# Dense stage: VectorE's program reordered, its output sums taken bank by bank, and the sums of g moved from GpSimd to VectorE

## What was changed

VectorE runs combine, right behind take_g of the same step, and split_lo of the step before follows both. The seven sums of collect are taken in the last step of a group instead of in the first of the next: three ahead of take_g, four behind split_lo, each behind a signal for the bank it reads (m_done) instead of one for all. ScalarE's split_g stands behind split_y and gate_y from group 1 on, and its copy of a half bank at the end of the step. GpSimd keeps the gathers, which are asked for at step 0 of a group instead of step 2.

```diff
@@ -1579,8 +1579,8 @@
             (S4, W22, 3, 0))
 PLAIN = ((G11, 0, 0, 0), (G21, 1, 0, 0), (G12, 0, 2, 2), (G22, 1, 2, 2))
 POSTS = 7
-RING_Y = 6
-BANK_FREE = (2, 3, 6, 7)
+BANKS = 3
+BANK_FREE = (1, 3, 6, 7)
 
 
 def dense(nc, w_out, id_sb, y_dram, w_hi, w_lo, w_at, free_at, pos_i, gate, out):
@@ -1651,6 +1651,7 @@
         glo_done = sem("glo_done")
         g_used = sem("g_used")
         m1_copied = sem("m1_copied")
+        m_done = sem("m_done")
         post_step = sem("post_step")
         o_stored = sem("o_stored")
         block = ctx.enter_context(nc.Block())
@@ -1771,6 +1772,8 @@
                         op = nc.tensor.matmul(m_ps[:, bank, side, :], rows, cols[:, w, :],
                                               start=m == 0 and side == 0 and h == 0, stop=m == KP - 1 and h == 2,
                                               skip_group_check=True)
+                    if m == KP - 1 and side == 1:
+                        op.then_inc(m_done, 1)
                 op.then_inc(g_used, 1)
 
             turn_y(0, 0)
@@ -1862,11 +1865,11 @@
 
             def copy_m1(g):
 
-                act.wait_ge(g_used, (g + 1) * KP)
+                act.wait_ge(m_done, BANKS * (g - 1) + 1)
                 if g == GROUPS - 1:
 
                     act.wait_ge(o_stored, 16 * g)
-                nc.scalar.activation(o_sb[:, 1, 0:HALF_D], m_ps[:, 0, 0, :], ACT.Identity).then_inc(m1_copied, 1)
+                nc.scalar.activation(o_sb[:, 1, HALF_D:D], m_ps[:, 0, 0, :], ACT.Identity).then_inc(m1_copied, 1)
 
             act.wait_ge(bias_set, 1)
             for m in range(EARLY):
@@ -1879,13 +1882,9 @@
             split_g(0)
             for step in range(LAST_PAIR):
                 g, m = pair_of(step)
-                if m == 0 and g == 1:
-                    evac_first()
-                elif m == 0 and g > 1:
-                    copy_m1(g - 1)
                 if step + 2 < LAST_PAIR:
                     read_h(step + 2)
-                if step + 1 < LAST_PAIR:
+                if g == 0 and step + 1 < KP:
                     split_g(step + 1)
                 if step + EARLY < KP:
                     split_w(step + EARLY)
@@ -1898,7 +1897,13 @@
                         gate_y(g + 1)
                     if m >= KP - DEPTH - 2 and m < KP - DEPTH:
                         split_y(g + 1, m - (KP - DEPTH - 2))
-            copy_m1(GROUPS - 1)
+                if KP <= step + 1 < LAST_PAIR:
+                    split_g(step + 1)
+                if m == KP - 1:
+                    if g == 0:
+                        evac_first()
+                    else:
+                        copy_m1(g)
 
         @block.gpsimd
         def _(pool):
@@ -1913,18 +1918,6 @@
                     t = g * GT + i
                     pool.indirect_dma_start(y_sb[:, i, :], None, y_dram, bass.IndirectOffsetOnAxis(
                         pos_i[:, t:t + 1], 0)).then_inc(gathered[g % 2], 16)
-
-            def combine(step):
-                g = g_raw[step % 2]
-                done = 2 * KP + 3 * (step - KP)
-
-                pool.wait_ge(g_done, step + 1)
-                nc.gpsimd.tensor_tensor(g[:, S1, :], g[:, G21, :], g[:, G22, :], ALU.add).then_inc(sum_step, 1)
-                nc.gpsimd.tensor_tensor(g[:, S3, :], g[:, G11, :], g[:, G21, :], ALU.subtract).then_inc(sum_step, 1)
-                pool.wait_ge(sum_step, done + 1)
-                nc.gpsimd.tensor_tensor(g[:, S2, :], g[:, S1, :], g[:, G11, :], ALU.subtract).then_inc(sum_step, 1)
-                pool.wait_ge(sum_step, done + 3)
-                nc.gpsimd.tensor_tensor(g[:, S4, :], g[:, G12, :], g[:, S2, :], ALU.subtract).then_inc(s_done, 1)
 
             def sum_w(m):
                 w = wo_raw[m]
@@ -1944,8 +1937,7 @@
                     gather(1)
             for step in range(KP, LAST_PAIR):
                 g, m = pair_of(step)
-                combine(step)
-                if m == 2 and g + 1 < GROUPS:
+                if m == 0 and g + 1 < GROUPS:
                     gather(g + 1)
 
         @block.vector
@@ -1976,6 +1968,18 @@
                 nc.vector.tensor_tensor(g_raw[r][:, 0:4, :].rearrange("p k t -> p (k t)"), hd_ps[step % DEPTH][:],
                                         curve[r][:], ALU.subtract).then_inc(g_done, 1)
 
+            def combine(step):
+                g = g_raw[step % 2]
+                done = 2 * KP + 3 * (step - KP)
+
+                dve.wait_ge(g_done, step + 1)
+                nc.vector.tensor_tensor(g[:, S1, :], g[:, G21, :], g[:, G22, :], ALU.add).then_inc(sum_step, 1)
+                nc.vector.tensor_tensor(g[:, S3, :], g[:, G11, :], g[:, G21, :], ALU.subtract).then_inc(sum_step, 1)
+                dve.wait_ge(sum_step, done + 1)
+                nc.vector.tensor_tensor(g[:, S2, :], g[:, S1, :], g[:, G11, :], ALU.subtract).then_inc(sum_step, 1)
+                dve.wait_ge(sum_step, done + 3)
+                nc.vector.tensor_tensor(g[:, S4, :], g[:, G12, :], g[:, S2, :], ALU.subtract).then_inc(s_done, 1)
+
             def split_lo(step):
                 r = step % 2
 
@@ -2012,23 +2016,32 @@
                 nc.vector.tensor_tensor(wo_lo[m][:, at, :], wo_raw[m][:, at, :], wo_hi[m][:, at, :].bitcast(F32),
                                         ALU.subtract).then_inc(wo_split, 1)
 
-            def collect(g):
-                first = [o_sb[:, 1, 0:HALF_D], o_sb[:, 1, HALF_D:D], o_sb[:, 0, 0:HALF_D], o_sb[:, 0, HALF_D:D]]
-                o11, o12, o21, o22 = first
+            def collect(g, first):
+                o11, o12, o21, o22 = [o_sb[:, 1, 0:HALF_D], o_sb[:, 1, HALF_D:D], o_sb[:, 0, 0:HALF_D], o_sb[:, 0, HALF_D:D]]
                 done = posts_of(g - 1)
-
-                dve.wait_ge(m1_copied, g)
-                nc.vector.tensor_tensor(o12, m_ps[:, 1, 1, :], o11, ALU.add).then_inc(post_step, 1)
-                dve.wait_ge(post_step, done + 1)
-                nc.vector.tensor_tensor(o11, m_ps[:, 0, 1, :], o11, ALU.add).then_inc(post_step, 1)
-                nc.vector.tensor_tensor(o22, m_ps[:, 1, 0, :], o12, ALU.add).then_inc(post_step, 1)
-                dve.wait_ge(post_step, done + 3)
-                nc.vector.tensor_tensor(o21, m_ps[:, 2, 0, :], o22, ALU.add).then_inc(post_step, 1)
-                nc.vector.tensor_tensor(o12, m_ps[:, 2, 1, :], o12, ALU.add).then_inc(post_step, 1)
-                dve.wait_ge(post_step, done + 4)
-                nc.vector.tensor_tensor(o22, m_ps[:, 2, 1, :], o22, ALU.add).then_inc(post_step, 1)
-                dve.wait_ge(post_step, done + 5)
-                nc.vector.tensor_tensor(o12, m_ps[:, 3, 0, :], o12, ALU.add).then_inc(post_step, 1)
+                banks = BANKS * (g - 1)
+                if first:
+
+                    dve.wait_ge(m1_copied, g)
+                    nc.vector.tensor_tensor(o11, m_ps[:, 0, 1, :], o12, ALU.add).then_inc(post_step, 1)
+
+                    dve.wait_ge(m_done, banks + 2)
+                    dve.wait_ge(post_step, done + 1)
+                    nc.vector.tensor_tensor(o12, m_ps[:, 1, 1, :], o12, ALU.add).then_inc(post_step, 1)
+                    dve.wait_ge(post_step, done + 2)
+                    nc.vector.tensor_tensor(o22, m_ps[:, 1, 0, :], o12, ALU.add).then_inc(post_step, 1)
+                else:
+
+                    dve.wait_ge(m_done, banks + 3)
+                    dve.wait_ge(post_step, done + 3)
+                    nc.vector.tensor_tensor(o21, m_ps[:, 2, 0, :], o22, ALU.add).then_inc(post_step, 1)
+                    nc.vector.tensor_tensor(o12, m_ps[:, 2, 1, :], o12, ALU.add).then_inc(post_step, 1)
+                    dve.wait_ge(post_step, done + 4)
+                    nc.vector.tensor_tensor(o22, m_ps[:, 2, 1, :], o22, ALU.add).then_inc(post_step, 1)
+
+                    dve.wait_ge(g_used, (g + 1) * KP)
+                    dve.wait_ge(post_step, done + 5)
+                    nc.vector.tensor_tensor(o12, m_ps[:, 3, 0, :], o12, ALU.add).then_inc(post_step, 1)
 
             nc.vector.memset(bend_bias[:], BEND_BIAS)
             nc.vector.memset(end_bias[:], -TANH_END).then_inc(bias_set, 1)
@@ -2043,11 +2056,9 @@
             take_g(1)
             for step in range(LAST_PAIR):
                 g, m = pair_of(step)
-                if m == 0 and g > 1:
-                    collect(g - 1)
                 if step + 2 < LAST_PAIR:
                     bend_h(step + 2)
-                if step + 1 < LAST_PAIR:
+                if step + 1 < KP:
                     split_lo(step + 1)
                 if step + EARLY < KP:
                     split_w(step + EARLY)
@@ -2055,11 +2066,18 @@
                     split_t(step + EARLY - KP)
                 if g + 1 < GROUPS and m >= KP - DEPTH - 2 and m < KP - DEPTH:
                     split_y(g + 1, m - (KP - DEPTH - 2))
+                if m == KP - 1 and g > 0:
+                    collect(g, True)
                 if step + 2 < LAST_PAIR:
                     take_g(step + 2)
+                if KP <= step + 2 < LAST_PAIR:
```

(6 more changed lines are left out.)

## The program it belongs to

```python
def _moe2_ref(x, w_in, w_out) -> np.ndarray:
    h = x @ w_in
    g = h - np.tanh(h)
    return (g @ w_out).astype(np.float32)

def reference(**kwargs):
    ...
    attn_out = _attn_ref(**attn_kwargs)
    B, H, S, D = attn_out.shape
    x = np.ascontiguousarray(attn_out.transpose(0, 2, 1, 3)).reshape(B * S, H * D)
    x = _moe_ref(x=x, **moe_kwargs)
    return _moe2_ref(x=x, **moe2_kwargs)
```

## Baseline

| what | us |
|---|---|
| median of three runs (lowest, highest) | 1059.85 (1058.54, 1060.08) |
| the profiled execution: its time, its span | 1059.43, 1057.6 |
| busy in the span: PE, DVE, ACT, POOL | 976.7, 644.9, 585.8, 603.4 |
| busy from 740 to 1040 us: PE, DVE, ACT, POOL | 290.8, 235.5, 185.3, 138.7 |
| last matmul starts its wait-free run, ends | 1047.16, 1049.93 |
| the seven last output sums on DVE, start to end | 1050.37, 1052.71 |

### One profiled run, no edit

The page is one execution under the profiler, slowest core; times in us unless marked ns, Lnnn a source line. Parts: engine busy times, 40 slices in busy tenths (PEclk is TensorE's granted clock), DMA queues, the critical chain, the costliest instruction groups (busy, mean ns, idle before and its releaser), DMA issues. The chain is left out here.

```text
span 1057.6 us, 20502 instructions
## 1 busy us (share of the span) xinstructions
PE 976.7 (92%) x6840; PEld 902.4 (85%) x6841; DVE 644.9 (61%) x1120; ACT 585.8 (55%) x1148; POOL 603.4 (57%) x515
## 2 busy tenths in 40 slices
PE   3899999999998799999999949998999999999995
PEld 2889899899997678888888848898999999999994
DVE  5677777777776851111111127977877778778774
ACT  2677777777776642232222226876666566566652
POOL 1998878888720159579958038053435544454442
PEclk9899999999999899999999979999999999999998
DMA  8767565565742365324441041010100101001000
GB/s 248 193 190 201 172 168 161 170 185 161 255 122 72 134 236 179 120 82 147 142 120 60 23 148 71 1 41 1 42 21 20 41 2 40 21 22 35 7 22 20
DMA packets 55945, 108.32 MB, mean 102 GB/s; under 512 B 17984, under 2 KB 23616, under 8 KB 53568
## 3 DMA queue, kind: packets, MB, share of 16 engines
q1 hardware_dynamic: 49088, 89.93, 29.0%
q0 software_dynamic: 3440, 11.27, 3.3%
q10 hardware_dynamic: 3344, 6.13, 1.7%
HBM read 61.89 MB, written 17.03 MB: 75 GB/s over the span
## 5 line engine op out<-in xcount | busy, mean ns | idle before, releaser
L1735 PE MATMUL hd_ps<-y_hi,w_hi 128*128 128x256 f32 x576 | 163.0, 283 | 9.3 <-DVE y_lo L1992 9.3
L1922 POOL TENSOR_TENSOR g_raw<-g_raw 128x128 f32<-128x128 f32 x64 | 44.2, 691 | 212.9 <-DVE g_raw L1976 212.8
L1735 PE MATMUL hd_ps<-y_hi,w_lo 128*128 128x256 f32 x576 | 161.6, 281 | 0.0
L1735 PE MATMUL hd_ps<-y_lo,w_hi 128*128 128x256 f32 x576 | 161.5, 280 | 0.0
L1771 PE MATMUL m_ps<-wo_hi,g_hi 128*128 128x256 f32 x448 | 129.0, 288 | 6.2 <-DVE g_lo L1985 5.3
L1837 ACT ACTIVATE g_hi<-g_raw 128x896 fp32r<-128x896 f32 x64 | 61.0, 954 | 122.8 <-POOL g_raw L1927 122.8
L1771 PE MATMUL m_ps<-wo_hi,g_lo 128*128 128x256 f32 x448 | 126.9, 283 | 0.0
L1771 PE MATMUL m_ps<-wo_lo,g_hi 128*128 128x256 f32 x448 | 126.6, 282 | 0.0
L1040 DVE TENSOR_REDUCE neg_max<-ps 128x1 f32<-128x576 f32 x144 | 108.0, 750 | 29.6 <-PE ps L586 27.1
L1056 DVE TENSOR_TENSOR pt_lo<-ps,pt_hi 128x512 fp32r<-128x512 f32 x144 | 99.3, 690 | 42.8 <-ACT pt_hi L803 41.0
L803 ACT ACTIVATE pt_hi<-ps 128x512 fp32r<-128x512 f32 x144 | 87.0, 604 | 59.4 <-PE ps L633 58.0
(11 more groups left out here) (262 smaller groups left out, 2663.5 us busy)
## 6 DMA issues: line engine op xcount, KB each, us to landing
k_st<-qk_split SPq DMA_DIRECT2D x64, 288.0 KB, 4.7
raw_qk<-in_qk SPq DMA_DIRECT2D x14, 1152.0 KB, 5.3
w_stage<-in_w SPq DMA_DIRECT2D x28, 512.0 KB, 3.7
q_st<-qk_split SPq DMA_DIRECT2D x60, 144.0 KB, 3.4
y_rows<-y_row ACTq DMA_DIRECT2D x20, 256.0 KB, 2.3
raw_v<-in_v SPq DMA_DIRECT2D x32, 128.0 KB, 2.3
w_stage<-in_w_in SPq DMA_DIRECT2D x8, 512.0 KB, 3.8
wo_raw<-in_w_out SPq DMA_DIRECT2D x8, 512.0 KB, 5.4
```

The lines of the kernel that those rows point to most:

```text
L1735: op = nc.tensor.matmul(hd_ps[step % DEPTH][:, k * G:(k + 1) * G], w[:, c, cols], y[r][:, c % 2, :], start=c == 0 and k == 0 and h == 0, s ...
L1922: nc.gpsimd.tensor_tensor(g[:, S1, :], g[:, G21, :], g[:, G22, :], ALU.add).then_inc(sum_step, 1)
```

## Timing with the edit

New time over old: 1.0126, so slower.

| | before | after |
|---|---|---|
| median of the runs, us | 1059.96 (4 runs, 1058.54 to 1061.18) | 1072.93 (4 runs, 1072.53 to 1074.51) |
| span of the profiled execution, us | 1057.6 | 1071.2 |
| busy, 840 to 940 us: PE, VectorE, GpSimd | 97.6, 77.3, 48.6 | 95.0, 88.8, 6.5 |

The change makes the kernel slower: ratio 1.0126, 95% interval 1.0108 to 1.0143, 13.0 us.

The account below looks back on a forecast made before the run. The prediction took TensorE to set the old pace and a slackless loop of TensorE and VectorE, 2.5 + 2.8 us, to bound the new: 1059.9 + 7 (seven groups) - 1.8 (end) = 1065 us, range 1053 to 1078.

Parts of the forecast that it names:

- the loop that it described: Dense stage: take_g(s+2) waits for down(s), then the sums and split_lo(s+1) precede down(s+1); 2.5 + 2.8 us, no slack.
- TensorE sets the pace before at 5.3 us a step: Middle of the dense stage: 24 upward and 21 downward matmuls, 2.8 and 2.5 us, make a 5.3 us step.
- VectorE has room for four sums of 0.9 to 1.0 us: VectorE's wait before g_lo leaves about 1.3 us free a step; the four sums of g fit, barely.
- The new loop is 2.5 + 2.8 us: Down product 2.5 us, then take_g, sums and split_lo 0.73 + 0.9 + 1.1 with signals, 2.8 us, equal to TensorE's up.
- Collect costs 2.2 us a group: Group's end: collect's first three sums cost about 1.0 us, the last four push the next bend, 1.2 us felt.
- 1.0 was forecast: Net growth per group: collect's 2.2 us less the y_lo wait of about 1.2; 7 us more over seven groups.
- The wait for y_lo, 1.2 us a group, goes: TensorE's wait for y_lo, about 1.2 us a group, disappears because ScalarE does split_y ahead of split_g.
- At the very end all but the last sums run under the matmuls, 1.8 us less: Kernel's end: output sums other than the last overlap with matmuls, saving 1.8 us.
- If four sums cost 0.2 us more, 56 steps add 11 us: Sensitivity of the slackless loop: four sums 0.2 us dearer in each of 56 steps add 11 us.

## Looking back

### Why the prediction was right in direction and wrong in size

It was forecast that the kernel would be slower, 1065 us in a range of 1053 to 1078; it took 1072.93. The direction and the loop that it described were right; the increase was 13.0 us and not 5, because the loop's length was mis-sized.

The main cause of the measured outcome is the order of VectorE's program. take_g of step s+2, the subtraction that writes g into its buffer, has to wait until the down product of step s has read the buffer that it overwrites, and behind take_g stand now both the four sums of g and the making of g_lo of step s+1, for which the next down product waits. The down product, take_g and these five operations follow one another, 2.75 + 2.90 = 5.65 us a step. The old step took 5.37, in a loop of take_g, the sums on GpSimd, g_hi on ScalarE and g_lo, without TensorE; TensorE's own work is some 5.3. With g_lo made ahead of take_g and nothing else altered the kernel took 1044.05 us, 28.9 less, and faster than before. With the sums of g on GpSimd, the gathers asked for at step 2 of a group as before, and all else as changed, it took 1049.11. Both the sums on VectorE and their place between take_g and g_lo are needed for the loss. The sums by themselves don't do harm on VectorE: the fastest of these kernels has them there.

- *TensorE sets the pace before at 5.3 us a step, and VectorE has room for four sums of 0.9 to 1.0 us.* Right for the sums; the pace before was the loop through GpSimd, 5.37 us, a little over TensorE's. From the end of take_g to the start of g_lo they took 0.98 us, and VectorE still waits 0.68 us in a plain step.
- *The new loop is 2.5 + 2.8 us, the same as TensorE's 5.3, so a plain step costs nothing.* This is the step that failed. The loop was the right one, but its two terms were mis-sized. The down product was put at 21 times the distance between matmuls; in a loop it counts from its first start to the signal of its last result, 2.75 us. The VectorE part was 2.90 with the signals, not 2.8. Together 5.65. The old step was taken as 5.3 too, though the starts of take_g are 5.37 apart. The missed 0.28 us a step make 2.2 us a group of eight steps, 16 us in seven groups.
- *Collect costs 2.2 us a group, because there is no slack.* Too high. It costs 1.2 us against a plain step of the new loop, since VectorE's wait of 0.68 us takes part of it in each of two steps, and the group's end cost 0.7 us before: a net 0.5. This error of 1.7 us a group hid most of the 2.2 missed in the loop: a full group grew by 1.85 us, where 1.0 was forecast. That the time lay inside the stated range is in part luck.
- *The wait for y_lo, 1.2 us a group, goes.* Right in kind. The two steps with y_lo cost 1.0 us more than plain ones before and 0.1 after. The first group also got shorter, 2.2 us by step 15, which wasn't forecast.
- *At the very end all but the last sums run under the matmuls, 1.8 us less.* Nearly right for what it counts: the last output sum ended 3.1 us behind the last matmul before and 1.6 after, 1.5 us less. But the last six steps and what follows them took 3.9 us longer in all. Six steps of the longer loop are 1.7 us of it. The granted clock sank too: one down product took 3.62 us instead of 2.75, and the last two, which run one behind the other, 7.6 us at a granted clock of 0.50 and then 0.77, where 21 matmuls more at 0.118 us give 5.2 (an estimate from 2.75). The forecast had no term for either. (The table of the time before gives 1052.71 us as the end of the last sum; it starts at 1052.62 and lasts 0.41.)
- *If four sums cost 0.2 us more, 56 steps add 11 us.* That a fifth of a microsecond in the loop comes back in every step was right: with one more operation of 0.20 us inside the loop the kernel took 1086.57 us, with the same operation outside it 1076.86.

### What to carry to other kernels

Work that moves to an engine with idle time is free only if it doesn't land between two signals that another engine waits for. Before placing it, write down the loop through both engines, each product from its first start to the signal of its last result and not by its rate, and compare with the busiest engine's step; where an older, ready operation of the same engine can go first, put it there. A transfer may be asked for earlier only if nothing that is needed sooner stands behind its wait on the same queue.

### What the runs showed of the hardware

**A wait on the instruction just issued costs VectorE 0.12 us.** Sums of 128 elements start 0.20 us apart (845.90 and 846.10), but the one that waits for the result just ahead of it starts 0.32 us later (846.42). The Trainium skill's page "VectorE: DVE Perf Modes", section "The DRAIN you can't avoid", says that in a chain of eight copies a semaphore behind each one "costs nothing extra". In this trace that holds for the signal alone, as each of the sums gives one and they still start 0.20 us apart; it doesn't hold for a wait on the sum just ahead, 0.32 us.

**VectorE and GpSimd slow each other.** In the kernel before, GpSimd's first and last sum take 0.84 and 0.81 us in a step while VectorE works, and 0.46 us in the last step, when VectorE is idle. The two sums between them, at 1038.61 and 1039.03, take 0.46 us, the first of them beside a VectorE operation that reads PSUM (L1961). The timeline of GpSimd in the kernel before:

```profile
1037.81 0.84 POOL L1922 TENSOR_TENSOR g_raw<-g_raw 128x128 f32<-128x128 f32 x1 [2.79 <-DVE g_raw L1976]
...
1039.57 0.81 POOL L1927 TENSOR_TENSOR g_raw<-g_raw 128x128 f32<-128x128 f32 x1
1043.17 0.46 POOL L1922 TENSOR_TENSOR g_raw<-g_raw 128x128 f32<-128x128 f32 x1 [2.79 <-DVE g_raw L1976]
...
1044.54 0.46 POOL L1927 TENSOR_TENSOR g_raw<-g_raw 128x128 f32<-128x128 f32 x1
```

The other way round, VectorE's predicated copy takes 901 ns on average from 740 to 1040 us before and 765 ns after, with GpSimd out of it: 0.14 us a step back. The Trainium skill's page "SBUF — State Buffer", section "🔬 SBUF: two separate sides", says that a GpSimd operation that reads SBUF and a VectorE operation with two SBUF inputs share one pair of ports, and that the one that starts first holds it for its whole instruction. The trace agrees as far as such pairs lengthen each other, 0.84 against 0.46 us on one side and 901 against 765 ns on the other; no run here shows who holds the ports.

**The granted clock at the end.** Without up products TensorE idles in each step of the loop. In the kernel after it was busy 1.09 us of 4, at full clock, and in the 4 us that followed the mean granted clock was 0.56, between its two levels of 1.2 and 2.4 GHz:

```profile
1048.00:1052.00 4.00, 1.09 (x10) 1.08 (x10) 3.77 (x8) 2.79 (x5) 0.00 (x0) 1.00 0.00 0
1052.00:1056.00 4.00, 2.53 (x15) 2.24 (x13) 2.26 (x7) 0.00 (x0) 0.00 (x0) 0.56 0.00 0
```

The down product that began at 1050.92 took 3.62 us instead of 2.75, and its loop grew from 5.65 to 6.52 us. In the kernel before the mean granted clock fell as well, to 0.72 from 1044 to 1048 us, and the down product that began at 1042.54 took some 4.3 us. It cost nothing there: the chain ran through the sums, g_hi and g_lo of the last step, and the next down product began at 1047.16, 0.3 us after the slow one had ended. The fall of the clock cost time where the loop led through TensorE.
